# Two orders changed in a fused attention and two-MLP kernel: the ninth chunk's last high part against the second pair's on ScalarE, and four pieces of the first chunk's attention work

**Profiler page.** One profiled execution on the slowest core, in us unless ns is written; L12 is line 12 of the kernel. 1 busy time (PEld: TensorE's weight loads), 2 busy tenths in 40 slices (PEclk: granted clock), 3 DMA queues, 4 the chain that ended last, 5 costly groups with the idle time before them and its releaser, 6 DMA issues.

```text
span 1217.8 us, 16162 instructions
## 1 busy us (share of the span) xinstructions
PE 1189.4 (98%) x6013; PEld 983.3 (81%) x6013; DVE 898.7 (74%) x1165; ACT 538.5 (44%) x744; POOL 307.4 (25%) x233
## 2 busy tenths in 40 slices
PE   7999999999999999999999999998889999999998
PEld 6778887887888888888888888896778888888887
DVE  7868678696774467878768787685788777777873
ACT  4443535335344344444344443443555555555542
POOL 5632414133141000000000000155532535353400
PEclk9999999999999999999999999999999999999999
DMA  9797887978865744362361623696445545353543
GB/s 235 225 276 257 245 258 225 275 226 260 273 203 169 259 167 171 103 221 91 121 207 52 223 88 104 190 277 190 130 147 171 184 125 187 123 188 123 166 137 121
DMA packets 211918, 225.07 MB, mean 185 GB/s; under 512 B 63208, under 2 KB 148224, under 8 KB 211712
## 3 DMA queue, kind: packets, MB, share of 16 engines
q1 hardware_dynamic: 206064, 212.50, 55.8%
q0 software_dynamic: 5728, 11.53, 3.1%
q10 hardware_dynamic: 48, 0.01, 0.0%
HBM read 128.51 MB, written 95.48 MB: 184 GB/s over the span
## 4 chain that ended last, share of the span: by engine, by line
PE 82%; DVE 7%; DMA 5%; POOL 2%; issue 2%; ACT 2%; SPq 0%; DVEq 0%; ACTq 0%; POOLq 0%
PE ps_y L1942 9%; PE ps_y L1944 8%; PE ps_y L1943 8%; PE ps_y L2028 5%; PE ps_y L2032 5%; PE ps_y L2030 5%; PE ps_y L2086 5%; PE ps_y L2087 5%; PE ps_y L2088 5%; PE ps_m L2032 3%; PE ps_m L2028 3%; PE ps_m L2030 3%; PE ps_m L2067 2%; PE ps_m L2069 2%; PE ps_m L2071 2%
## 5 line engine op out<-in xcount | busy, mean ns | idle before, releaser
L1942 PE MATMUL ps_y<-X,W 128*128 128x512 f32 x576 | 226.7, 394 | 0.0
L1944 PE MATMUL ps_y<-X,W 128*128 128x512 f32 x576 | 224.3, 389 | 0.0
L1943 PE MATMUL ps_y<-X,W 128*128 128x512 f32 x576 | 224.3, 389 | 0.0
L1419 DVE SCALAR_TENSOR_TENSOR gst<-gst,nslope,ps_y 128x512 f32<-128x512 f32 x144 | 104.7, 733 | 108.8 <-ACT gst L991 108.5
L991 ACT ACTIVATE gst<-ps_y 128x512 f32<-128x512 f32 x144 | 85.6, 596 | 222.0 <-PE ps_y L1944 170.4
L852 POOL TENSOR_TENSOR x2r<-x2r 128x256 f32<-128x256 f32 x18 | 23.6, 1313 | 422.2 <-DMA x2r<-x_scratch 422.2
L1942 PEld LDWEIGHTS ps_y<-X,W 128*128 128x128 f32 x576 | 108.1, 188 | 23.2
L1944 PEld LDWEIGHTS ps_y<-X,W 128*128 128x128 f32 x576 | 108.1, 188 | 22.8
L1943 PEld LDWEIGHTS ps_y<-X,W 128*128 128x128 f32 x576 | 108.2, 188 | 21.9
L2028 PE MATMUL ps_y<-rh,WOc 128*128 128x512 f32 (+1 forms) x320 | 118.7, 371 | 5.1 <-DVE rl L1581 5.1
L2086 PE MATMUL ps_y<-WO,zh 128*128 128x512 f32 x288 | 113.0, 392 | 6.0 <-DVE zl L1722 6.0
(11 more groups left out here) (189 smaller groups left out, 2510.1 us busy)
## 6 DMA issues: line engine op xcount, KB each, us to landing
g_scratch<-gst SPq DMA_DIRECT2D x144, 256.0 KB, 3.5
RX<-g_scratch SPq DMA_DIRECT2D x36, 512.0 KB, 3.6
z_scratch<-zb SPq DMA_DIRECT2D x36, 512.0 KB, 3.0
zt<-z_scratch SPq DMA_DIRECT2D x144, 128.0 KB, 2.9
ws_scratch<-whl SPq DMA_DIRECT2D x22, 512.0 KB, 4.3
RY<-g_scratch SPq DMA_DIRECT2D x18, 512.0 KB, 4.6
RZ<-g_scratch SPq DMA_DIRECT2D x18, 512.0 KB, 4.8
x2r<-x_scratch SPq DMA_DIRECT2D x18, 512.0 KB, 5.1
```

The source lines that it names most:

```text
L1419: nc.vector.scalar_tensor_tensor(gst[:, n % 3, :], gst[:, n % 3, :], nslope[:, f:f + 1], ps_y[:, f % 4, :], ALU.mult, ALU.add).then_inc(g_ ...
L1942: nc.tensor.matmul(o, W1[:, f, 0, a, :], x[:, 0, a, :], start=(a == 0), stop=False)
L1943: nc.tensor.matmul(o, W1[:, f, 0, a, :], x[:, 1, a, :], start=False, stop=False)
L1944: mm = nc.tensor.matmul(o, W1[:, f, 1, a, :], x[:, 0, a, :], start=False, stop=(a == KT - 1))
```

**Old kernel.**

| what | value |
| --- | --- |
| time, median of 3 (range) | 1222.59 us (1220.54 to 1223.72) |
| the profiled execution's own time | 1219.58 us |
| its span in the profile | 1217.8 us |
| TensorE matmul busy | 1189.4 us (98%) |
| VectorE busy | 898.7 us (74%) |
| ScalarE busy | 538.5 us (44%) |
| GpSimd busy | 307.4 us (25%) |
| chain that ended last | PE 82%, DVE 7%, DMA 5%, POOL 2%, issue 2%, ACT 2% |

**Task.**

```python
def _attn_ref(q, k, v):
    q_s = np.exp(q - np.max(q, axis=-1, keepdims=True))
    q_s = q_s / (np.sum(q_s, axis=-1, keepdims=True) + 1e-09)
    k_s = np.exp(k - np.max(k, axis=2, keepdims=True))
    k_s = k_s / (np.sum(k_s, axis=2, keepdims=True) + 1e-09)
    kv = np.einsum('bhsd,bhse->bhde', k_s, v)
    return np.einsum('bhsd,bhde->bhse', q_s, kv)

def _moe_ref(x, w_in, w_out, alpha):        # 4608x512 @ 512x2048 @ 2048x512
    h = x @ w_in
    g = np.maximum(h, 0.0) + alpha * np.minimum(h, 0.0)
    return g @ w_out

def _moe2_ref(x, w_in, w_out, g_ln):        # 4608x512 @ 512x1024 @ 1024x512
    h = x @ w_in
    e = np.exp(h - np.max(h, axis=-1, keepdims=True))
    solu = h * (e / (np.sum(e, axis=-1, keepdims=True) + 1e-09))
    mu = np.mean(solu, axis=-1, keepdims=True)
    var = np.mean((solu - mu) ** 2, axis=-1, keepdims=True)
    return ((solu - mu) / np.sqrt(var + 1e-06) * g_ln) @ w_out
```

**Patch.** Five edits, none of which adds or removes work:

- In the ninth chunk's down-projection ScalarE wrote the high part of the second tile pair, `x2_high(1)`, after the first step of the last product and ahead of the last `b_high`. Now it comes after both steps.
- VectorE's maxima of q for batch 1 are spread: pieces 0, 1 and 2 behind prelu 0, 1 and 2 instead of 0, 0 and 1, with piece 2 behind `k_columns`.
- TensorE's `k_transpose(1)` comes after up-projection 2 instead of 1.
- The five loads of v for batch 1 go out between the loads and stores of f = 3 to 7 instead of ahead of the loop.
- For every chunk but the last, the second half of the next batch's key maxima (`k_main(b + 1, 1)` and `k_rem`) moves from f = 9 to f = 10, where it stands behind the normalization of the key-value product (`kv_norm`).

```diff
@@ SyncE
             load_k(1)
-            load_v(1)
             load_q(1)
             store_xr(0)
...
                         load_w(f + 4)
                     if f > 0:
                         store_g(c, f - 1)
+                    if c == 0 and 3 <= f <= 7:
+                        load_v_part(1, f - 3)
@@ ScalarE
                     if t.u == LAST_U and t.k == 2:
                         x2_high(0)
-                if t.u == LAST_U and t.k == 6 and t.j == 0:
+                if t.u == LAST_U and t.k == 6 and t.j == 1:
                     x2_high(1)
@@ VectorE
                         if f == 0:
                             k_rem(b)
                             q_max(b, 0)
+                        if f == 1:
                             q_max(b, 1)
-                        if f == 1:
-                            q_max(b, 2)
                         if f == 2:
                             k_columns(b)
+                            q_max(b, 2)
...
                         if f == 8:
                             k_main(b + 1, 0)
-                        if f == 9:
+                        if f == 10:
                             k_main(b + 1, 1)
                             k_rem(b + 1)
@@ TensorE
                     up(c, f)
-                    if c == 0 and f == 1:
+                    if c == 0 and f == 2:
                         k_transpose(b)
                     if c == 0 and f == 3:
                         k_broadcast(b)
```

**Forecast.** TensorE, busy for 98% of the span, was taken to bound the kernel. A gain of 5.5 less 1.7 in chunk 0, about 3.8 us off 1222.6, gave 1218.7 us, between 1214.5 and 1222.5.

**Outcome.** The kernel needs nearly the same time, 0.35% less.

The changed kernel took 1218.78 us, the median of 20 runs (1215.75 to 1222.72). The kernel before took 1222.53 us in 20 runs beside it. The ratio is 0.9965, with a 95% interval of 0.9951 to 0.9978: about 4 us faster. The profiled spans are 1217.8 us before and 1214.6 us after.

A forecast was written before the change was run, and what follows sets the result against it.

The forecast's parts named there:

- The swap: Ninth chunk's last product: high part written about 820.6 us, low part ahead of GpSimd's long subtraction; about 6.0 us go.
- The late third pair: After the ninth chunk's last product: the third pair's low part may now come late; 0.5 us taken off the gain.
- The v load: Chunk 0: last v load, behind the seventh activation tile's store, lands about 60 us; TensorE waits some 3 us.
- The case with v in time: Chunk 0: activation chain slips ahead of GpSimd's work, so v is in time; total near 1215.5 us.
- The transposes and the other small waits of chunk 0: Chunk 0: later transposes win most of a 1.13 us wait, and other small waits some 0.5 us.

The follow-up runs named there:

- the first stage's edits alone: The changed kernel with the swap on ScalarE undone, leaving only the four edits of the first stage: 1222.82 us, ratio 0.9988.

**Why the sum was right and two of its terms were wrong.**

The change made the kernel 0.35% faster (1222.53 to 1218.78 us), and the forecast was 1218.7 us. The main cause is the one that was forecast: ScalarE wrote the ninth chunk's last high part ahead of the second pair's, and that took 5.5 us out of the stretch from the copy of `c11` to the first product of the second MLP (18.6 to 13.1 us). With that one edit alone the kernel took 1220.76 us beside 1223.25 us (ratio 0.9974, 0.9945 to 1.0002), which is not clear of noise by itself, but the same stretch was 6.0 us shorter: it took 12.6 to 13.1 us in all five kernels with the edit and 18.6 to 19.4 us in all three without it. Two other terms missed by about 3 us each by the traces, in opposite directions, and cancelled. That the total came out within 0.1 us was luck.

- **The swap, forecast at 6.0 us: right.** TensorE's wait of 4.27 us and its 3.5 us at half clock behind it both vanished; 4.27 and half of 3.5 make 6.0. The stretch is 5.5 us shorter in the changed kernel, and 6.0 us shorter with the swap alone. That the last low part would be quick again was also right: it no longer ran beside GpSimd's 4 us subtraction. On this the Trainium skill's SBUF — State Buffer, section "SBUF: two separate sides", says that VectorE's operations on two SBUF inputs and GpSimd's share a pair of ports, that whichever starts first keeps it for its whole instruction, and that the other is blocked. The trace agrees: the low part began at 825.57 us, while GpSimd subtracted from 824.67 to 828.65 us, and took 4.17 us, and two of them took 2.89 us together in the changed kernel.
- **The late third pair, forecast at 0.5 us: it cost 3.7 us.** This term was mis-sized. The forecast saw that the third pair's low part could come late, but moved its load forward along with everything else. The load did go out 6.4 us earlier, at 829.3 us instead of 835.7 us, but only 7 us behind the last load of the second output weights (820.8 and 822.0 us), which itself took 16.7 us and landed at 838.7 us; in the kernel before that load had landed at 839.3 us. So the third pair's load took 10.5 to 11.4 us instead of 6.0 to 6.1 us, and GpSimd began its sums only 2 us earlier (839.84 us instead of 841.80 us). TensorE waited 2.4 us for the low part and soon after ran 3.3 us at half clock, where it had not waited in the kernel before. With the weight loads issued behind the third pair's sums the load landed in 4.4 to 5.5 us, that wait vanished, the stretch took 34.2 us as before instead of 38.0 us, and the kernel took 1214.22 us (ratio 0.9937, 0.9910 to 0.9964). The same edit on the kernel before won nothing (1.0017, 0.9991 to 1.0044), so it is the swap that makes these loads matter. Another way was not tried: in GpSimd's program the third pair's low part stands behind the fourth pair's sums, which ran until 848.0 us, while its high part was written by 845.6 us; by an estimate from these rows, the low part ahead of those sums would have been ready 2.3 us earlier. On the load, the Trainium skill's DMA: Bandwidth & Descriptors, section "Queues, rings and completion order", says that each DMA engine goes round-robin between the queues that have work; that agrees with the load on SyncE's queue taking 5 us longer with GpSimd's 4 MB still on their way. The DMA share of the profile's view was 1.17 while it was on its way, 1.05 in the kernel before, and 0.87 with the weight loads moved.
- **The v load, forecast to make TensorE wait 3 us and chunk 0 lose 1.7 us net: there was no such wait, and TensorE was 0.9 us ahead at the copy of `c11`.** The step that failed is when the last v load would land. It stands behind the store of the seventh activation tile, and that store, at 57.02 us before, was put at about 55.5 us; it went out at 53.37 us, the load at 53.75 us, and it landed in 3.0 us instead of 4.4 us, at 56.8 us. TensorE reached the product at 56.88 us. With the weight loads late as well, TensorE waited 0.5 us there, so the load is only just in time. The tile came early because a small VectorE operation of the q sums, which had taken 4.34 us beside GpSimd (from 51.78 us), took 1.25 us this time (from 51.23 us). The case with v in time was named in the forecast at 1215.5 us; it was taken for the less likely one, and the 3.3 us from there to the measured time are about what the third pair cost beyond its 0.5 us. The mechanism itself is real: with the v loads two steps later the product waited 6.5 us and the kernel took 1229.1 us (1.0051, 1.0026 to 1.0075).
- **The transposes and the other small waits of chunk 0, forecast at 1.6 us: about right, 2.1 us measured.** The 1.13 us wait ahead of the key transposes is gone. The key-value product began 28.8 us behind the first up-projection instead of 30.9 us. With the v loads put back ahead of the loop it was 29.8 us, so part of it may come from moving them, as the weights were then ready earlier (34.62 against 36.06 us for the fifth piece); how it divides is not shown, as two kernels with the same first stage differ by up to 0.8 us here. Between the key-value product and the copy of `c11` the changed kernel's trace is 0.7 us longer, but that stretch took 757.2 to 762.2 us over the eight traces, so the 0.9 us left at its end is one pair of executions and not a measured gain. The time of the first stage's edits alone, 1222.82 us (0.9988, 0.9958 to 1.0019), is too close to that of before to confirm or deny any of this; it rests on the traces.

Not settled: why the small operation of the q sums escaped GpSimd in the changed kernel. It goes with the place of the v loads. In the four kernels with them ahead of the loop it took 4.34 or 4.35 us, also with all other edits in place; in the three with them at f = 3 to 7 it took 1.25 or 1.26 us; and with them two steps later, 3.35 us. An earlier start is not the reason, as it was quick from 51.82 us too, with the first stage's edits alone. Through which of GpSimd's or ScalarE's instructions this comes was not tried. The new place of the normalization, the spread maxima of q and the later transposes were not measured each by itself either. TensorE's waits for the normalization were 1.0, 2.4 and 4.0 us in all in the three kernels with it in its old place and at most 1.7 us in the five with it in its new one, which points to a gain but is too scattered to size it.

**What to carry to other kernels.**

When a wait is removed from the critical engine, follow not only the work behind it but the loads that it releases: they start earlier, among other traffic. Here the same load took 6 us near the end of the landing of 4 MB of weights, 11 us when it went out 6.4 us earlier, and 4.4 to 5.5 us with the weights out of its way; so big loads with slack should be issued behind small ones that are needed soon. Count a wait on TensorE of some microseconds together with the half-clock stretch behind it; here that added between 1.7 us (behind 4.3 us of waiting) and about 4.2 us (behind 6.5 us).

A sum that comes out right can hide terms that cancel. Cut both traces at the same few events and compare stretch by stretch, and look at further traces of the same code before a difference of 1 us is given a cause.

**What was not expected of the hardware.**

Which of VectorE and GpSimd gets through first can seem to turn on tenths of a microsecond or less. In the control (weight loads late, on the kernel before) the profiled execution was a long one, 1231.9 us, and holds this pair, with TensorE's line behind it:

```profile
854.02 5.11 DVE L1702 SCALAR_TENSOR_TENSOR e<-h,st,e 128x1024 f32<-128x1024 f32 x1
```

```profile
854.05 4.00 POOL L880 TENSOR_TENSOR x2lb<-x2r,x2hb 128x1792 fp32r<-128x1792 f32 x1 [2.22 <-ACT x2hb L1128]
```

```profile
860.72 0.80 PE L2067 MATMUL ps_m<-W2c,x2hb 128*128 128x512 f32 x1 [5.34 <-DVE h11t L1678]
```

VectorE began 0.03 us ahead of GpSimd by these records and still took 5.11 us, so at this distance the recorded starts do not tell which of the two gets through. In the changed kernel with late weight loads VectorE's began at 844.84 us and GpSimd's at 845.08 us; there VectorE's took 1.29 us, and GpSimd's was the longer one, 4.93 us. With GpSimd held up TensorE's wait for `h11t` was 1.3 us; with VectorE held up it was 5.3 us, and the stretch from the first product of the second MLP to its first output product took 41.5 us against 34.2 us.

How long the lower clock level lasted differed as well. Behind the 4.27 us wait TensorE was back at full clock after 3.5 us. Behind the 2.4 us wait it ran 1.0 us at full clock, and then 3.3 us at half. Behind the 5.3 us wait just shown the granted clock was 0.50 for the next 5.3 us. Behind the 6.5 us wait with the v loads two steps later it had fallen before TensorE went on (0.52 from 58.70 to 62.79 us) and stayed at 0.50 through 9.5 us of work, of which 6.0 us were the key-value product's 80 small matmuls.
